# Moving the small-matmul burst one block earlier at the ends of two token tiles, and issuing a weight load first in its slot

### What does this kernel compute?

```python
for t in range(S):
    kt, vt, rt = (k[:, :, t], v[:, :, t], r[:, :, t])
    cur = np.einsum('bhd,bhe->bhde', u[None] * kt, vt)
    y[:, :, t] = np.einsum('bhd,bhde->bhe', rt, state + cur)
    state = w[None, :, :, None] * state + np.einsum('bhd,bhe->bhde', kt, vt)
...
g = x @ w_gate
silu = g * (1.0 / (1.0 + np.exp(-g)))
val = x @ w_val
return (silu * val @ w_out).astype(np.float32)
...
rms = np.sqrt(np.mean(x * x, axis=-1, keepdims=True) + 1e-06)
xn = x / rms * rms_g
```

### What does the change do?

The low burst at the ends of tiles 0 and 1 is put behind down 10 (slot 34) and not behind the next tile's gate 0 and down 11 (slot 35). All spots that are worked out from that number move with it. For chunk 4: the high burst, with its ScalarE takes, from slot 32 (val 11) to slot 31 (gate 11); VectorE's `sum_state` and `take_block` from slot 33 to 32, where they stand behind the split of x. For chunk 8 the same, one tile on. The load of the blocks for the weight sums stands first in its slot in the DMA queue.

```diff
 EARLIEST = (3, 15, 27)
 EVERY = (-1, 9, 18, 27)
+
+AHEAD = 2
+BEFORE_LAST = -2
 LOW_AT = {2 + _j: _s for _j, _s in enumerate(EARLIEST)}
 for _t in range(1, TILES1 - 1):
     for _j, _s in enumerate(EVERY):
-        LOW_AT[FIRST[_t + 1] + 1 + _j] = _t * SLOTS + _s
+        LOW_AT[FIRST[_t + 1] + 1 + _j] = _t * SLOTS + (BEFORE_LAST if _s < 0 and _t <= AHEAD else _s)
...
-
-AHEAD = 2
...
                     at = t * SLOTS + s
+                    for u in range(0, GROUPS, 3):
+                        if MAKE_AT[u] - 3 == at:
+                            load_raw2(u // 3)
                     for g in range(2, NCH + 1):
...
                     for u in range(GROUPS):
-                        if u % 3 == 0 and MAKE_AT[u] - 3 == at:
-                            load_raw2(u // 3)
                         if MAKE_AT[u] + 5 == at:
                             store_sums(u)
```

### Where does the old version spend its time?

The page is one execution under the profiler, slowest core; times in us unless marked ns, Lnnn a source line. Parts: engine busy times, 40 slices in busy tenths (PEclk is TensorE's granted clock), DMA queues, the critical chain, the costliest instruction groups (busy, mean ns, idle before and its releaser), DMA issues.

```text
span 970.8 us, 23913 instructions
## 1 busy us (share of the span) xinstructions
PE 949.8 (98%) x9426; PEld 789.3 (81%) x9426; DVE 666.2 (69%) x1074; ACT 404.6 (42%) x853; POOL 550.3 (57%) x441
## 2 busy tenths in 40 slices
PE   6989999999999999999999999999999999999998
PEld 4989988888888888888888888778888778888887
DVE  6887667576857756675425967788677799577670
ACT  5544333234333433433343545445633346344423
POOL 7798866566666666466242406688516788211134
PEclk9999999999999999999999999999999999999999
DMA  7654443435434343533242436443154341344201
GB/s 263 243 164 139 142 140 113 162 125 175 176 125 152 135 152 102 191 134 114 84 158 60 174 138 215 141 163 108 48 213 175 130 163 55 103 179 163 82 1 66
DMA packets 51360, 135.12 MB, mean 139 GB/s; under 512 B 7409, under 2 KB 10929, under 8 KB 51249
## 3 DMA queue, kind: packets, MB, share of 16 engines
q1 hardware_dynamic: 51248, 133.58, 39.7%
HBM read 107.30 MB, written 25.17 MB: 136 GB/s over the span
## 4 chain that ended last, share of the span: by engine, by line
PE 82%; POOL 7%; issue 5%; DVE 3%; DMA 1%; ACT 1%; SPq 0%; DVEq 0%; POOLq 0%; ACTq 0%
PE ps_down L954 8%; PE ps_down L955 7%; PE ps_down L956 7%; PE ps_val L954 6%; PE ps_val L955 6%; PE ps_val L956 6%; PE ps_gate L954 6%; PE ps_gate L955 6%; PE ps_gate L956 6%; PE ps_level L1063 4%; PE ps_level L1268 3%; PE ps_level L1270 3%; PE ps_level L1269 3%; PE ps_val L1268 1%; PE ps_val L1270 1%
## 5 line engine op out<-in xcount | busy, mean ns | idle before, releaser
L2068 POOL TENSOR_TENSOR h_lo<-h_raw,h_hi 128x512 fp32r<-128x512 f32 (+1 forms) x84 | 112.3, 1338 | 208.1 <-ACT h_hi L1380 199.3
L954 PE MATMUL ps_down<-h_hi,down_hi 128*128 128x512 f32 (+1 forms) x360 | 135.4, 376 | 0.8 <-POOL h_lo L2068 0.8
L955 PE MATMUL ps_down<-h_hi,down_lo 128*128 128x512 f32 (+1 forms) x360 | 132.6, 368 | 0.0
L956 PE MATMUL ps_down<-h_lo,down_hi 128*128 128x512 f32 (+1 forms) x360 | 132.6, 368 | 0.0
L1667 DVE TENSOR_TENSOR h_raw<-h_raw,ps_val 128x512 f32<-128x512 f32 (+1 forms) x84 | 51.1, 608 | 90.7 <-PE ps_val L956 88.6
L1380 ACT ACTIVATE h_hi<-h_raw 128x512 fp32r<-128x512 f32 (+1 forms) x84 | 48.0, 571 | 139.9 <-DVE h_raw L1667 139.9
L954 PE MATMUL ps_gate<-x_hi,up_weights 128*128 128x512 f32 (+1 forms) x252 | 94.5, 375 | 0.0
L954 PE MATMUL ps_val<-x_hi,up_weights 128*128 128x512 f32 (+1 forms) x249 | 90.4, 363 | 1.7 <-ACT y_last L1426 1.7
L955 PE MATMUL ps_gate<-x_hi,up_weights 128*128 128x512 f32 (+1 forms) x252 | 91.6, 363 | 0.0
L956 PE MATMUL ps_gate<-x_lo,up_weights 128*128 128x512 f32 (+1 forms) x252 | 91.6, 363 | 0.0
L955 PE MATMUL ps_val<-x_hi,up_weights 128*128 128x512 f32 (+1 forms) x249 | 90.1, 362 | 0.0
(11 more groups left out here) (296 smaller groups left out, 2366.2 us busy)
## 6 DMA issues: line engine op xcount, KB each, us to landing
ring<-sums_dram SPq DMA_DIRECT2D x72, 640.0 KB, 4.9
r_block<-in_r_blk_dram SPq DMA_DIRECT2D x22, 768.0 KB, 4.9
chunk_in<-in_a_t_dram SPq DMA_DIRECT2D x24, 512.0 KB, 3.7
chunk_in<-in_a_n_dram SPq DMA_DIRECT2D x22, 384.0 KB, 4.5
sums_dram<-sum_lo SPq DMA_DIRECT2D x24, 320.0 KB, 3.0
staging<-in_weights_dram SPq DMA_DIRECT2D x18, 384.0 KB, 4.0
raw<-in_blocks_dram SPq DMA_DIRECT2D x8, 576.0 KB, 5.9
sums_dram<-sum_hi SPq DMA_DIRECT2D x12, 320.0 KB, 2.4
```

The source lines that it names most:

```text
L954: nc.tensor.matmul(dst, w_hi, x_h, start=first, stop=False)
L955: nc.tensor.matmul(dst, w_lo, x_h, start=False, stop=False)
L956: return nc.tensor.matmul(dst, w_hi, x_l, start=False, stop=last)
L2068: nc.gpsimd.tensor_tensor(h_lo[:, f % 3, 0:WIDTH[t]], h_raw[:, f % 2, 0:WIDTH[t]], h_hi[:, f % 3, 0:WIDTH[t]].bitcast(F32), ALU.subtract). ...
```

### How long did it take before?

| | |
|---|---|
| profiled execution | 972.65 us, span 970.8 us, mean granted TensorE clock 0.993 |
| TensorE busy | 949.8 us, 98% of the span |
| VectorE, ScalarE, GpSimd busy | 666.2, 404.6, 550.3 us |
| TensorE waits between 30 and 300 us, longest kinds | GpSimd `k_level` 2.0 us in 2, ScalarE `y_last` 1.7 us in 2, issue 1.4 us in 1 |
| chain that ended last | TensorE 82%, GpSimd 7%, issue 5%, VectorE 3% |

### What did the forecast say?

TensorE, busy 98% of the span, was taken to bound the kernel; stalls for take_block outweighed the saved copy waits, making val 0 1.8 + 1.2 = 3.0 us later. Forecast 977.0 us, range 973.8 to 980.0.

### Faster or slower?

The edit cost 0.87% of the run time.

The changed kernel took 982.75 us (median of 6 runs, 977.05 to 983.66) against 973.57 us (6 runs, 970.87 to 975.71) for the kernel before: ratio 1.0087, 95% interval 1.0067 to 1.0108. It is 9.2 us slower, outside the forecast range, and the interval lies clear of 1.

A forecast was written before the change was run, and what follows sets the result against it.

The forecast's parts named there:

- the wait: Ends of tiles 0 and 1: TensorE idles 2.6 and 3.5 us before the moved low burst until take_block is done.
- the price of the lower clock: Behind the first stall: a stretch at the lower clock could add 1.6 us, named but not in the sum.
- the length of the x_lo splits: VectorE, ahead of take_block: no change in the splits' length was allowed for in take_block's 82.4 and 138.4 us.
- the copy waits: Before the next tile's first val block: waits of 0.86 and 0.85 us for the burst result's copy are removed.
- The terms that the forecast named for this point: take_block 5.5 and 5.9 us behind val 11; high burst 1.2 ahead, 0.4 scaling leaves, ScalarE takes 1.9 ahead.
- the forecast sum: Ends of tiles 0 and 1: val 0 begins 1.8 and 1.2 us later, together 3.0 us slower.
- the high burst, moved along: Now ahead of val 11: its 1.2 us on TensorE and 1.9 us of ScalarE takes stand before take_block's inputs.
- the moved load: DMA queue: moving the load is worth nothing, since TensorE nowhere waits for it.
- the issue gap inside the second burst: End of tile 1: the 1.4 us gap vanishes, fetched during the stall; if it stays, add 1.4 us.
- the forecast's word: Second burst, end of tile 1: the issue gap's instructions are "fetched" during the stall, so its 1.4 us vanishes.
- The forecast for the other side: Block product in time; copy waits (1.7 us), issue gap (1.4) and slow stretch (1.6) go: 968.9 us; chance of faster 0.12.
- the slow stretch: At 144 us in the kernel before: lower clock costing 1.6 us, saved if the block product is in time.

### Why was the prediction wrong?

The direction and the wait were right; the size was not. The forecast was 977.0 us, 973.8 to 980.0, and the kernel took 982.75 us. The step that failed is the price of the lower clock: the forecast left it out of its sum and named 1.6 us beside it, and it cost about 6.4 us (5.3 by the ratios). A smaller miss is the length of the x_lo splits, 1 us at each place. The main cause of the 9 us: at the ends of the two 256-token tiles the burst now comes to TensorE before VectorE has made its block product, TensorE stands idle for 3.62 and 4.44 us (TensorE's first matmul at 84.13 us, 0.11 us behind VectorE's operation), and its clock then falls to half speed for the burst and the blocks behind it. With VectorE's `sum_state` and `take_block` (the state sum and the block product) alone put ahead of the x_lo splits (the low part of the next tile's x), and TensorE's program unchanged, the kernel took 970.56 us, against 972.89 us for the kernel before.

1. *Right: the copy waits go.* The 0.86 and 0.85 us that the first val block waited for the copy of the burst's result are gone in the profile after.

2. *Right: the burst waits for `take_block`, behind the x_lo splits.* The burst begins 0.1 us behind that operation at both places, though the profile names no releaser for the gap, and both gaps vanish with the order on VectorE turned round.

3. *The gaps were forecast at 2.6 and 3.5 us and measured 3.62 and 4.44 us.* `take_block` was put 4.8 and 5.7 us behind the end of val 11, and it ended 5.8 and 6.7 us behind it. The terms that the forecast named for this point give 82.7 and 138.2 us, before ScalarE's takes of the high burst (1.9 us, now ahead of the x splits) are counted, where it put down 82.4 and 138.4. The term that was mis-sized is the x_lo splits, taken over at the durations of before:

```profile
78.49 1.41 DVE L1708 TENSOR_TENSOR x_lo<-x_raw,x_hi 128x256 fp32r<-128x256 f32 x2 [0.23 <-ACT x_hi L1411]
...
80.44 1.84 POOL L2111 TENSOR_TENSOR pair_prod<-chunk_in,w_block 128x768 f32<-128x768 f32 x1
```

The three took 2.3 us before (77.62 to 79.90) and 3.42 us after. The last of them took 2018 ns against 956 ns at the most before: it began at 80.9 us, 0.2 us behind GpSimd's `pair_prod` product (80.66 to 82.64), and ended 0.3 us behind its end; before, that product began at 80.44 us, when the splits were over. At tile 1 the longest took 2283 ns beside a GpSimd product from 142.45 to 144.70 us, and ended 0.55 us behind its end; the three took 4.04 us against 3.15 us before. The Trainium skill, "SBUF — State Buffer", section "SBUF: two separate sides", says that a VectorE operation with two SBUF inputs and a GpSimd operation that reads SBUF exclude each other on a shared port pair, for the whole of the instruction that starts first. The traces agree with that. With VectorE's order turned round, a split that began at 79.6 us, behind a product of 79.35 to 81.35 us, took 2034 ns; with the gaps filled by matmuls, the last split began at 79.4 us, ahead of a product that began at 80.06 us, and took no more than 954 ns. No run here moved the GpSimd product by itself.

4. *Wrong: the lower clock stood beside the sum and not in it.* The prediction said that a stretch at the lower clock behind the first gap "could add 1.6 us", the size of the one before, and left it out of the likeliest case. In the profile after, the clock reads 0.50 from 82.6 to 92.8 us: the burst took 2.2 us more and gate 0 with down 11 took 1.75 us more. It fell at tile 1 too, at 144.0 us, with the burst at half speed until 150.85 us. With the gaps filled by matmuls whose result nobody reads, the clock stayed full and the kernel took 975.69 us, against 972.89 us for the kernel before: 2.8 us, where the forecast sum had 3.0 (973.6 + 3.0 is 976.6 us; it put down 977.0). The other 6.4 of the 9.2 us (5.3 by the ratios) are the clock. That the first figure is so near the sum is partly chance: without the low clock the two sites cost 2.4 + 2.1 us up to val 0 where the sum had 1.8 + 1.2, and the 1.6 us stretch at the lower clock from 144 us on in the kernel before, which the sum kept, was gone. Six runs of the changed kernel itself show the same: those of granted clock 0.991 and 0.993 took 978.25 and 977.05 us, the four of 0.984 to 0.986 took 982.71 to 983.66 us. The Trainium skill, "TensorE: Matmul & The Clock Gate", Part 1, has two clock states, 1.2 and 2.4 GHz, and the choice between them made by how busy TensorE has been. The trace agrees: 0.50 behind idle time, 1.00 in the same place with the idle time filled.

5. *Right: the high burst, moved along, has its share.* With the two high bursts alone put back behind val 11, the gaps measured 2.49 and 2.74 us and the kernel took 976.12 us against 972.47 us.

6. *Right: the moved load is worth nothing.* With that part alone the kernel took 972.86 us against 972.89 us.

7. *Not shown: the issue gap inside the second burst vanishes, fetched during the stall.* The kernel before has an idle gap of 1.40 us, with no releaser, inside its burst at the end of tile 1. It is gone in the profile after, but it is gone as well in the profile with the load alone moved, where no stall stands in front of the burst; so its absence does not speak for the stall. Gaps of the kind also came back: 1.32 us in the first burst with the block product ahead, 1.87 us there with the high burst held, 1.95 us in the second burst with the first alone moved. The traces have a hint for the forecast's word: these three gaps and the one before end 1.2 to 1.5 us behind the end of a 16 KB transfer of the instruction queue q8 (the one before: 139.35 to 140.28 us, gap until 141.53 us), and where the gap is missing with the load alone moved, that transfer had ended at 138.69 us, early in the burst (138.19 to 140.6 us). No run tested it; the cause stays open.

The forecast for the other side, 968.9 us if the block product were in time, was near what the turned order gave, 970.56 us. Of the 4.7 us that it counted as saved, 3.0 were the issue gap and the slow stretch, and both are missing in the profile with the load alone moved (969.69 us) too, so they are not in every execution; the turned order has a gap of 1.32 us and 0.34 us of waiting for x_lo besides.

### What carries over to other kernels?

Before work is moved up on a busy engine, look at each operand that it waits for and at what stands ahead of that operand's producer in its own program order; here four instructions of VectorE in another order decide over 12 us. If the sum shows TensorE idle for some microseconds, put the lower clock behind it into the likeliest case, counted over all work that follows until the clock is back. Durations of VectorE operations can be taken over to another place only if the same GpSimd operations run beside them there. A gap that a profile gives to "issue" may still be a wait: compare its end with the ends of the operations that the program waits for there. And a short gap in one profile need not be in the next execution of the same work: look at a second trace before its price goes into a sum.

### What did the runs show of the hardware that was not expected?

With idle gaps of 3.62 and 4.44 us on TensorE the granted clock read 0.50 for 10.2 and 6.8 us, of which 8.7 and 4.4 us were work. With the high burst held back, behind a gap of 2.49 us (until 79.69 us), it fell at 81.68 us, just as a second gap of 1.87 us began; with a single gap of 2.74 us it stayed at 1.00. In the kernel before, gaps of 1.40 and 0.85 us, both over by 142.80 us, were followed by 0.50 from 143.84 to 147.25 us; with the 0.85 us gap alone there (the load alone moved) it stayed at 1.00. Matmuls with no reader (14 in 3.36 us, 17 in 4.04 us) kept the clock at 1.00. A VectorE operation that took 0.53 to 0.96 us in the kernel before took 2.02 us when it began 0.2 us behind a GpSimd operation of 1.98 us.
